# Orders of ScalarE, VectorE and loads redone in a fused attention and two-layer network kernel

## What was changed

- Loads: first keys' maxima in three chunks, first unit's weights behind the first queries; `v_tok` in three pieces with a semaphore each; the second batch's `v_tok` goes to another buffer and waits for the values of tile 5 of the first batch instead of the first batch's sums. The second batch's raw keys have a buffer of their own.
- The first batch's value sums stand two tiles later, its values seven tiles behind the scores instead of five. The second batch's value sums stand behind all first-batch tiles and behind p1 and p2 of unit 0.
- Second-batch attention starts one unit later; its last tile is finished beside the first network's output product.
- The gate unit's quarter in the accumulator is copied first, and its SiLU taken later from the copy; the SiLU of the other quarters is split.
- The first weight sums and one input difference go to GpSimd; two input differences are made in two parts. High and low parts of the first units' operands are prepared in another order, some inside the first batch's tile loop. Block sums of V are placed by ScalarE and its DMA queue.

```diff
 FIRST = TILES // 2
+VLAG = 7
...
-        k_b = at("k_b", 75776, [4, COLS // SUB, PAIRS, SUB])
+        k_b = at("k_b", 59392, [4, COLS // SUB, PAIRS, SUB])
...
             def load_v_tok(b):
                 if b:
-                    sp.wait_ge(v_sum_done, b)
+                    sp.wait_ge(attn_done, VCH)
                 src = v_rows[b, WINDOW:WINDOW + S, :].rearrange("(c p) d -> p c d", p=P)
-                for c in range(0, VCH, VCH // 2):
-                    sp.dma_start(v_tok[:, c:c + VCH // 2], src[:, c:c + VCH // 2]).then_inc(v_tok_loaded[b], 16)
+                for c in range(0, VCH, 2):
+                    sp.dma_start(v_tok[b][:, c:c + 2], src[:, c:c + 2]).then_inc(v_tok_loaded[b][c // 2], 16)
...
-            load_k_raw(0, 1)
+            for c in range(3):
+                load_k_raw(0, c)
             load_qk(0)
+            load_w(0)
             load_qk(1)
+            load_qk(2)
             load_v_tok(0)
-            load_qk(2)
+            load_qk(3)
             load_v(0)
             load_v(1)
-            load_qk(3)
-            load_first_sums(0)
+            load_qk(4)
             load_v(2)
-            load_w(0)
-            load_qk(4)
+            load_qk(5)
             load_v(3)
-            load_first_sums(1)
-            load_qk(5)
+            load_w(1)
             load_v(4)
             load_v(5)
-            load_w(1)
-            load_k_raw(1, 0)
-            load_k_raw(1, 1)
+            for c in range(3):
+                load_k_raw(1, c)
             load_v_tok(1)
-            sp.wait_ge(scores_done, 8)
...
                     last.then_inc(v_sum_done, 1)
                 if s % 2 == 0:
                     pr = s // 2
                     pe.wait_ge(v_first_loaded[pr] if pr < FIRST else v_late_loaded[pr % 2], v_count(pr))
-                    if s in (0, 4):
-                        pe.wait_ge(v_first_sums[s // 4], 16)
+                    if s == 0:
...
                 if s > LAST_A:
                     pe.wait_ge(late_out, s - LAST_A)
                 else:
-                    pe.wait_ge(masked_ready, LAST_A)
+                    pe.wait_ge(v_sum_ready, 2)
                 transposes(s, quads(AT1))
 
...
                 scores(s)
-                if 1 <= s <= 3:
-                    value_sums(0, 2 * s - 2)
                 if s >= 3:
                     if s == 3:
                         pe.wait_ge(selected, 1)
                     if s >= 4:
                         pe.wait_ge(prob_t_ready, s - 3)
                     transposes(s - 3, trans_ps)
-                if s >= 5:
-                    if s >= 7:
-                        pe.wait_ge(first_out, s - 6)
-                    values(s - 5, attn_ps[(s - 5) % 2])
-            for s in range(LAST_A, LAST_A + 5):
+                if 3 <= s <= 5:
+                    value_sums(0, 2 * s - 6)
+                if s >= VLAG:
+                    if s >= VLAG + 2:
+                        pe.wait_ge(first_out, s - VLAG - 1)
+                    values(s - VLAG, attn_ps[(s - VLAG) % 2])
+            for s in range(LAST_A, LAST_A + VLAG):
                 if s < LAST_A + 3:
                     pe.wait_ge(prob_t_ready, s - 3)
                     transposes(s - 3, trans_ps)
-                pe.wait_ge(first_out, s - 6)
-                values(s - 5, attn_ps[(s - 5) % 2])
-                if s < LAST_A + 3:
-                    value_sums(1, 2 * (s - LAST_A))
-                elif s == LAST_A + 3:
+                pe.wait_ge(first_out, s - VLAG - 1)
+                values(s - VLAG, attn_ps[(s - VLAG) % 2])
+                if s == LAST_A + VLAG - 3:
                     p1(0)
+                elif s == LAST_A + VLAG - 2:
                     p2(0)
-                else:
-                    p1(1)
-                    late_scores(LAST_A)
-                    p2(1)
+            for c in range(0, VCH, 2):
+                value_sums(1, c)
+            p1(1)
+            p2(1)
 
             for k in range(PHASES):
                 u1 = PH_U0[k] + PH_LEN[k] - 1
                     if u >= 2:
                         p1(u)
                         p2(u)
-                    if late and 1 <= r < LAST_A - 1:
-                        late_scores(LAST_A + 1 + r)
+                    if late and r >= 2:
+                        late_scores(LAST_A + r)
                     if r:
                         p4(u - 1)
                     p6(u)
-                    if late:
-                        late_transposes(LAST_A + r)
+                    if late and r >= 2:
+                        late_transposes(LAST_A + r - 1)
                     if r:
                         p3(u - 1)
                     p5(u)
-                    if late and r == 0:
+                    if late and r == 1:
+                        late_transposes(LAST_A)
                         late_scores(LAST_A + 1)
                     p7(u)
-                    if late:
-                        values(LAST_A + r, tile_out(AT1))
+                    if late and r == 0:
+                        late_scores(LAST_A)
+                    elif late:
+                        values(LAST_A + r - 1, tile_out(AT1))
                 if k < 2:
-                    out1(k, 0, (0, 1, 2, 4, 6, 7))
...
 
             def exponentials(s):
                 act.wait_ge(max_ready, s + 1)
             def copy_trans(s, src):
                 act.wait_ge(trans_done, s + 1)
...
 
+            def silu_c11(u):
+                act.wait_ge(c11_ready, u + 1)
+                if u >= 2:
+                    act.wait_ge(h_pool, 3 * (u // 2))
+                nc.scalar.activation(silu[:, 0], part[:, u % 2, 0], ACT.Silu).then_inc(silu_c11_ready, 1)
+
             def silu_rest(u):
                 act.wait_ge(c12_ready, u + 1)
-                if u >= 2:
-                    act.wait_ge(h_pool, 3 * (u // 2))
-                nc.scalar.activation(silu[:, 0:3], part[:, u % 2], ACT.Silu).then_inc(silu_ready, 1)
+                nc.scalar.activation(silu[:, 1:3], part[:, u % 2, 1:3], ACT.Silu)
+                act.wait_ge(c21_act, u // 2 + 1)
+                nc.scalar.activation(silu[:, 3], silu[:, 3], ACT.Silu).then_inc(silu_ready, 1)
 
 
...
+            w_hi_a(0)
+            w_hi_b(0)
             for s in range(LAST_A):
-                if s == 3:
-                    copy_v_sum(0)
                 if s >= 3:
                     copy_trans(s - 3, trans_ps)
                 exponentials(s)
+                if s == 3:
+                    w_hi_s(0)
+                elif s == 5:
+                    copy_v_sum(0)
+                    place_first_sums()
             copy_trans(LAST_A - 3, trans_ps)
-            w_hi_a(0)
+            x_part_hi(0, X_B11)
             copy_trans(LAST_A - 2, trans_ps)
-            x_part_hi(0, X_B11)
             x_part_hi(0, X_B21)
+            w_hi_a(1)
             copy_trans(LAST_A - 1, trans_ps)
-            copy_v_sum(1)
-            w_hi_a(1)
-            w_hi_s(0)
-            w_hi_b(0)
+            x_part_hi(0, X_T2, 0)
+            x_part_hi(0, X_T1, 0)
             p1_copy(0)
             x_part_hi(0, X_T2)
             x_part_hi(0, X_T1)
-            exponentials(LAST_A)
             x_part_hi(0, X_T3)
+            x_part_hi(0, X_T4)
+            x_part_hi(0, X_B22)
+            copy_v_sum(1)
+            place_late_sums(0)
+            place_late_sums(1)
 
...
                     if r:
                         u3_copy(u - 1)
                     if u:
                         p1_copy(u)
+                        if late and r >= 2 and is_gate(u):
+                            silu_rest(u - 2)
                         if u < u1:
                             w_hi_a(u + 1)
-                    if u == u1:
+                    if late and r == 1:
+                        exponentials(LAST_A)
+                    if u == u1 and k:
                         wout_part_hi(k, 0)
-                    if late and r:
-                        late_copy_out(LAST_A + r - 1)
-                    if r and k >= 2:
+                        hid_part_hi(k, 0)
+                    if late and r >= 2:
+                        late_copy_out(LAST_A + r - 2)
+                    if gate_before or r and k >= 2:
                         take_c21(u - 1)
                     u2_copy(u)
-                    if u == 0:
-                        x_part_hi(0, X_T4)
-                        x_part_hi(0, X_B22)
                     if late:
-                        copy_trans(LAST_A + r, quads(AT1))
-                        if r < LAST_A - 1:
-                            exponentials(LAST_A + 1 + r)
+                        if r >= 2:
+                            copy_trans(LAST_A + r - 1, quads(AT1))
+                        if u < u1:
+                            w_hi_b(u + 1)
+                            w_hi_s(u + 1)
+                        if r == 1:
+                            copy_trans(LAST_A, quads(AT1))
+                    if late and r:
```

(175 more changed lines are left out.)

131 lines of the change are left out of this document (74 added, 57 removed).

## What the kernel has to compute

```python
# q, k, v: (2, 8, 768, 64) float32
k_sum = k.reshape(B, H, nb, 32, D).max(axis=3)
v_sum = v.reshape(B, H, nb, 32, D).mean(axis=3)
scores_l = scale * q @ k^T, kept where |i - j| < 16
scores_s = scale * q @ k_sum^T + log(32)
a = softmax(concat[scores_l, scores_s]);  x = a @ concat[v, v_sum]
...
# x: 1536 tokens x 512; w_gate, w_val: 512 x 1536; w_out: 1536 x 512
g = x @ w_gate;  x = (g * sigmoid(g) * (x @ w_val)) @ w_out
# w_in: 512 x 2048; second w_out: 2048 x 512
h = x @ w_in
g = where(h >= 1, h, where(h <= -1, 0, (h + 1)**2 / 4));  out = g @ w_out
```

## Baseline

| | before |
|---|---|
| time, median of 3 (lowest to highest) | 664.49 us (663.77 to 664.93) |
| profiled execution: time, span | 665.31 us, 663.4 us |
| TensorE matmuls busy | 603.1 us (91%) |
| VectorE / ScalarE / GpSimd busy | 473.6 / 356.8 / 66.5 us |
| DMA, share of the 16 engines that queue q1's packets took | 27.9% |
| mean granted TensorE clock | 0.967 |

### Its profile

One profiled execution on the slowest core, in us unless ns is written; L12 is line 12 of the kernel. 1 busy time (PEld: TensorE's weight loads), 2 busy tenths in 40 slices (PEclk: granted clock), 3 DMA queues, 4 the chain that ended last, 5 costly groups with the idle time before them and its releaser, 6 DMA issues.

```text
span 663.4 us, 10020 instructions
## 1 busy us (share of the span) xinstructions
PE 603.1 (91%) x3720; PEld 548.3 (83%) x3720; DVE 473.6 (71%) x773; ACT 356.8 (54%) x708; POOL 66.5 (10%) x69
## 2 busy tenths in 40 slices
PE   2866478889889999999999999998999999989998
PEld 1453368779779999999999999997877899978886
DVE  5654766767675765788867666897799678968843
ACT  2662456675857454555454545655465456646532
POOL 2330012121312000121112000000000000000000
PEclk9977887999989999999999999999999999989999
DMA  9694402413305120222421210142112042101112
GB/s 328 190 293 173 120 33 96 127 58 103 95 1 169 57 64 32 64 64 66 140 81 48 64 49 32 64 139 67 49 48 65 30 164 78 46 33 47 65 63 96
DMA packets 32144, 59.77 MB, mean 90 GB/s; under 512 B 3168, under 2 KB 6752, under 8 KB 31840
## 3 DMA queue, kind: packets, MB, share of 16 engines
q1 hardware_dynamic: 32096, 59.13, 27.9%
HBM read 54.66 MB, written 3.15 MB: 87 GB/s over the span
## 4 chain that ended last, share of the span: by engine, by line
PE 73%; DVE 12%; ACT 6%; DMA 4%; issue 2%; SPq 2%; POOL 0%; ACTq 0%; DVEq 0%
PE ps L507 37%; PE ps L644 16%; PE ps L616 15%; DMA v_tok<-v_rows_dram 4%; PE ps L458 2%; ACT prob L737 2%; ACT w_hi L789 1%; DVE w_lo L1054 1%; DVE rel L1103 1%; DVE h L1106 1%; DVE hid_lo L1097 1%; PE ps L473 1%; ACT L831 1%; ACT L737 1%; PE ps L480 1%
## 5 line engine op out<-in xcount | busy, mean ns | idle before, releaser
L507 PE MATMUL ps<-x_hi,w_hi 128*128 128x384 f32 x560 | 194.0, 346 | 18.8 <-ACT silu L831 14.5
L507 PE MATMUL ps<-x_hi,w_lo 128*128 128x384 f32 x560 | 189.8, 339 | 0.0
L507 PE MATMUL ps<-x_lo,w_hi 128*128 128x384 f32 x560 | 189.7, 339 | 0.0
L507 PEld LDWEIGHTS ps<-x_hi,w_hi 128*128 128x128 f32 x560 | 106.9, 191 | 23.9 <-issue 20.1
L507 PEld LDWEIGHTS ps<-x_hi,w_lo 128*128 128x128 f32 x560 | 107.0, 191 | 0.1
L507 PEld LDWEIGHTS ps<-x_lo,w_hi 128*128 128x128 f32 x560 | 106.9, 191 | 0.0
L847 ACT ACTIVATE wout_hi<-wout_raw 128x512 fp32r<-128x512 f32 x56 | 35.4, 632 | 98.6 <-PE ps L644 52.0
L644 PE MATMUL ps<-wout_hi,hid_lo 128*128 128x512 f32 x192 | 76.7, 399 | 5.2 <-DVE hid_lo L1097 5.1
L644 PE MATMUL ps<-wout_hi,hid_hi 128*128 128x512 f32 x192 | 76.4, 398 | 0.8 <-DVE wout_lo L1091 0.8
L644 PE MATMUL ps<-wout_lo,hid_hi 128*128 128x512 f32 x192 | 76.1, 396 | 0.0
L1091 DVE TENSOR_TENSOR wout_lo<-wout_raw,wout_hi 128x512 fp32r<-128x512 f32 x56 | 39.3, 702 | 41.8 <-ACT wout_hi L847 41.5
(11 more groups left out here) (91 smaller groups left out, 905.4 us busy)
## 6 DMA issues: line engine op xcount, KB each, us to landing
w_raw<-w_dram SPq DMA_DIRECT2D x80, 256.0 KB, 2.9
wout_raw<-w_dram SPq DMA_DIRECT2D x56, 256.0 KB, 2.6
k_a<-k_t_dram SPq DMA_DIRECT2D x10, 384.0 KB, 6.6
v_tok<-v_rows_dram SPq DMA_DIRECT2D x4, 768.0 KB, 14.0
out_dram<-y_out SPq DMA_DIRECT2D x12, 256.0 KB, 2.1
q_a<-q_t_dram SPq DMA_DIRECT2D x10, 256.0 KB, 4.7
v_s<-v_rows_dram SPq DMA_DIRECT2D x6, 384.0 KB, 11.4
v_a<-v_rows_dram SPq DMA_DIRECT2D x6, 384.0 KB, 5.8
```

What stands on the lines that cost most here:

```text
L507: last = nc.tensor.matmul(dst, lhs, rhs, start=start and kk == 0 and i == 0, stop=kk == 1 and i == 2, skip_group_check=not start)
```

## A guess before measuring

The prediction took TensorE's waits for other engines in the first 200 us as what the change could win. Its terms summed as 664.5 - 11 - 11 + 1 = 643.5 us; it forecast 643 us, between 633 and 656 us.

## Measured

Faster: a run takes 5.9% less time than it did.

The kernel after takes 625.24 us (624.35 to 626.31, 4 runs) where the kernel before takes 664.71 us in the same session: ratio 0.9407, 95% interval 0.9382 to 0.9431, that is 39.5 us or 5.9% faster. The forecast was 643 us, between 633 and 656 us. The profiled executions differ by 663.4 - 622.5 = 40.9 us.

A forecast was written before the change was run, and what follows sets the result against it.

The forecast's parts named there:

- both places that it named: The hand-over from attention to the first network, and the loop of units with late tiles; each was to gain 11 us.
- 11 us at the hand-over from attention to the first network: Value sums move into TensorE's idle hole and the v_tok wait goes: at most 15.5 us, less remaining waits, so -11 us.
- 11 us in the loop of units: Copying the gate quarter first removes 14.5 us of SiLU waits in five pairs; 11 us at most was counted on.
- 1 us lost: Operand preparation in the first tile loop and the late batch's last tile beside the output product: +1 us together.
- hardly a gap from 200 us on: TensorE is nearly gapless after 200 us, so the change must earn its time in the first 200 us.
- 3 us of waiting for the late load: At the hand-over, v_tok's load starts only after tile 5's values; about 3 us of waiting for it was expected.
- put the exponentials into the chain as a limit: In the loop of units, the exponentials and VectorE's w_lo stay in the chain, holding the gain to 11 us at most.

## Afterwards

### Why the prediction was wrong

The measured time, 625.24 us, lies 18 us below the forecast of 643 us and outside its range. The direction and both places that it named were right. Two terms were missing from its sum: the clock, and a stage behind 200 us.

**The clock was left out.** The prediction added up idle time of TensorE only: 11 us at the hand-over from attention to the first network, 11 us in the loop of units, 1 us lost. In the profiles idle time fell by 21.2 us outside the second network, against its sum of 21 us. That this agrees so well is in part luck. The loop's idle time fell by 8.4 us and not 11, that of the stretch up to the hand-over's end by 13.0 us, and this holds two amounts that the prediction didn't have and that nearly cancel: 7.0 us of waits for the first batch's keys and its rows of V (`v_tok`) went, and a wait of 7.4 us for a DMA came.

TensorE's busy time for the same 3720 matmuls fell as well, from 603.1 to 588.6 us, because matmuls behind the long gaps had run at the lower of the two clock levels (1.2 and 2.4 GHz): in the kernel before, behind a wait of 6.6 us, the granted clock from 82 to 87 us was 0.50. The profile before had told it: granted clock 0.79 from 55 to 66 us, 0.78 from 69 to 83 us, 0.93 in the loop; after the change the hand-over's last stretch and the loop show 1.00. The gaps were shown to be the cause: with nothing removed and extra matmuls placed in them, the kernel before became 5.7 us faster (loop), 3.1 us faster (second network) and 2.7 us faster (hand-over), 11.4 us together before rounding, and the clock from 48 to 83 us and in the loop rose to 1.00. That the rest of the 14.5 us is clock too is read from the granted clock, not tested. The Trainium skill, "TensorE: Matmul & The Clock Gate", section "Part 1: The HAM clock gate", says that an idle TensorE is throttled to half rate and that activity releases the throttle. The traces agree, with the 0.50 behind the wait and the 1.00 where the gaps are filled.

**A whole stage was left out.** The prediction said that TensorE has hardly a gap from 200 us on and looked at the first 200 us only. There were two waits of 2.6 us at the start of the second network's output products, and one edit removed them: it makes the high and low parts of the first chunk of hidden values earlier. Put alone into the kernel before it gave 8.7 us; taken out of the kernel after it cost 7.1 us. Of the 8.7 us 5.1 us are the waits, and TensorE's busy time fell by 4.3 us, from 603.1 to 598.8 us (the clock had been 0.81 over the 9 us behind the first wait). 14.5 us of shorter matmuls in the whole kernel and 5.2 us of idle time here make 19.7 us, which is the gap between the forecast gain (21 us) and that of the profiles (40.9 us).

**Hand-over, forecast 11 us.** The prediction moved the second batch's sums of V into the stretch where TensorE had stood idle, and expected 3 us of waiting for the late load of their input `v_tok`. That wait did not occur: the load was issued at 48.5 us, and the sums ran without a gap from 57.1 us on. The move by itself gave only 5.0 us in the kernel before, because VectorE's copies of attention tiles (5.9 us of waits) and the normalising of the first late tile (5.0 us) came last instead. Putting the sums back into the kernel after, with the load still late, costs 9.4 us. With the late tiles put back one unit in the kernel after, the time stayed at 624.1 us, so their deferral, which makes the hand-over look 9.5 us shorter, is no cause of the result.

**Loop, forecast 11 us.** The prediction counted on the wait for the SiLU of a gate unit's accumulator quarter going away once that quarter is copied first. The loop did get 11.5 us shorter, but not by the copy alone. With the gate quarter copied first the kernel before gained 8.0 us; TensorE then waited for ScalarE's next copy out of the accumulator, which stands behind the rest of its work. Splitting the SiLU made it 10.5 us. The change also puts the next unit's weight parts ahead of the exponentials; putting them behind costs the kernel after 6.0 us. The prediction put the exponentials into the chain as a limit. With the parts behind them TensorE waits 4.7 us for that copy, with the parts ahead of them 0.4 us, so that limit hung on the order.

**Preparation inside the first tiles, which with the last late tile was forecast to cost 1 us.** Splitting unit 0's weights into high and low parts there is a gain: behind the tile loop it costs 2.7 us. What the prediction missed at this place was a cost: TensorE waits 7.4 us for the DMA that brings the block sums of V to the tiles. With ScalarE placing them for four tiles and not two, the kernel took 617.3 us, so the change gave back about 8 us of what it could have won.

**The main cause.** Orders were redone so that TensorE's waits go: 26.4 us of idle time and, with it, 14.5 us of matmuls' time at the lower clock. By parts in the kernel before: 8.7 us for the hidden chunk's parts, 10.5 us for the quarter with the split SiLU, 5.0 us for the sums, 24.1 us for the three together. Of the remaining 15.5 us, 6.0 us are the weights' place ahead of the exponentials and about 3 us the orders of the hand-over; 6 to 7 us stay open. The traces show shorter waits for the first loads there, but no run put them back alone.

### What to carry to other kernels

Price a long gap of TensorE at its own length plus the matmuls that follow it at the lower clock: here 26.4 us of idle time removed brought 14.5 us more. Read from the granted clock whether a gap has that price: two gaps of 2.6 us had it, while the loop of the kernel after, with waits of up to 0.9 us, shows 1.00. Compare every phase of a diff with TensorE's waits of that phase, however small the edit: one pair of calls moved by a few lines was worth 8.7 us of 664. When a wait is removed, read what stands next in the order of the engine that releases the following instruction, for that is what comes last then, and undo single parts in the new kernel before you credit a stage's gain to them, since work that is only deferred makes one stage shorter and a later one longer.

### What the hardware showed that was not expected

- Work added in the gaps makes the kernel faster: 30 extra small matmuls in each of two gaps of 6.6 us took the granted clock from 48 to 83 us from 0.81 to 1.00, and 2.7 us off the kernel.
- A DMA of 640 KB within the chip took 13.4 us from issue to landing on ScalarE's queue, and 10.7 us when 1.5 MB of loads issued before it on SyncE's queue were held back; those loads cost 2.7 us of it. The Trainium skill, "DMA: Bandwidth & Descriptors", section "Queues, rings and completion order", says that each DMA engine takes turns between its queues, packet by packet. The trace agrees: the loads of the other queue lengthened this transfer, by 2.7 us, but it landed at 40.9 us, ahead of the last of them, which was issued before it and took at least 18.2 us from issue to landing.
